# Two phase ends of a one-core attention, mixture-of-experts and ELU kernel: another order of VectorE's work, and joins as whole operations

### Which function is being tuned?

```python
x = attention(q, k, v)                    # 4 x 8 heads x 576 x 64; half of the heads local, half strided
P = exp(x @ w_gate - max); 8 Sinkhorn steps on P
out = zeros(2304, 512)
for e in range(8):                        # w1[e]: 512 x 1024, w2[e]: 1024 x 512
    out += P[:, e:e+1] * (relu(x @ w1[e]) @ w2[e])
h = out @ w_in                            # 512 x 2048
g = where(h > 0, h, exp(min(h, 0)) - 1)   # ELU
y = g @ w_out                             # 2048 x 512
```

### What was edited?

In `change_step` VectorE's operations are put in another order: the split of x block 6 comes after U3 and C22; the evictions of T2, H12 and T4 come earlier among the ELU sums and low halves; C21 and C12 are made earlier; the sum of E11 comes after the evictions of T3 and T2; and the work on block 21 comes last. TensorE's, ScalarE's and SyncE's programs are the same. In `combine` GpSimd does each of the seven joins of a fast phase as one operation on 128 x 2 x 384 elements, where it took four of 192 columns. Nothing is computed otherwise.

```diff
@@ combine (GpSimd)
-                for c in range(2):
-                    for t0 in (0, HTOK // 2):
-                        cut = (slice(None), c, slice(t0, t0 + HTOK // 2))
-                        ins = pool.tensor_tensor(dst[cut], a[cut], b[cut], op)
-                ins.then_inc(combined, 1)
+                pool.tensor_tensor(dst, a, b, op).then_inc(combined, 1)
@@ change_step (VectorE)
                 split_x(PHASE[n], 5)
-                split_x(PHASE[n], 6)
                 evict_seven(u, T_T1)
                 make_u3(n)
                 make_c22(n)
+                split_x(PHASE[n], 6)
                 evict_seven(u, T_T3)
+                make_c21(n)
+                evict_seven(u, T_T2)
                 elu_sum(n, E11, elu[E11][:, :], up_ps(n, W))
-                make_c21(n)
+                make_c12(n)
                 elu_sum(n, E22, c22[:, :], c22[:, :])
-                evict_seven(u, T_T2)
+                evict_seven(u, T_H12)
                 elu_lo(n, H11, elu[E11][:, :])
-                make_c12(n)
+                evict_seven(u, T_T4)
                 elu_sum(n, E21, c21[:, :], c21[:, :])
-                evict_seven(u, T_H12)
                 elu_lo(n, H21, c21[:, :])
-                evict_seven(u, T_T4)
```

### What did one profiled run look like?

One profiled execution on the slowest core, in us unless ns is written; L12 is line 12 of the kernel. 1 busy time (PEld: TensorE's weight loads), 2 busy tenths in 40 slices (PEclk: granted clock), 3 DMA queues, 4 the chain that ended last, 5 costly groups with the idle time before them and its releaser, 6 DMA issues.

```text
span 1979.1 us, 32084 instructions
## 1 busy us (share of the span) xinstructions
PE 1955.5 (99%) x10993; PEld 1852.3 (94%) x10993; DVE 1610.7 (81%) x2402; ACT 808.4 (41%) x1594; POOL 1387.9 (70%) x1538
## 2 busy tenths in 40 slices
PE   8999999999999999999999999999999999999999
PEld 7888988889998999999999999999999999999997
DVE  5779998878887788788888988888888888877766
ACT  5874454333443232223222477322222222356554
POOL 5659989888875778878888889588787777741000
PEclk9999999999999999999999999999999999999999
DMA  8638888988887777778787677677777778645653
GB/s 156 123 103 314 292 296 295 315 302 315 299 305 280 264 252 265 246 260 267 251 272 266 213 272 275 238 258 258 259 252 252 263 247 295 233 159 193 232 192 112
DMA packets 255052, 491.88 MB, mean 249 GB/s; under 512 B 62154, under 2 KB 119916, under 8 KB 247724
## 3 DMA queue, kind: packets, MB, share of 16 engines
q1 hardware_dynamic: 211900, 371.37, 56.7%
q10 hardware_dynamic: 42128, 116.11, 15.7%
q0 software_dynamic: 864, 2.36, 0.5%
HBM read 344.47 MB, written 145.31 MB: 247 GB/s over the span
## 4 chain that ended last, share of the span: by engine, by line
PE 87%; DVE 6%; POOL 2%; issue 2%; ACT 1%; SPq 1%; DMA 0%; DVEq 0%; ACTq 0%; POOLq 0%
PE psum L1169 14%; PE psum L1172 13%; PE psum L1171 13%; PE psum L1268 7%; PE psum L1269 7%; PE psum L1270 7%; PE psum L1250 7%; PE psum L1252 7%; PE psum L1251 7%; PE psum L1091 1%; PE psum L1116 1%; DVE acc L1975 1%; POOL h_op L917 1%; DVE h_op L1901 1%; PE psum L1101 1%
## 5 line engine op out<-in xcount | busy, mean ns | idle before, releaser
L917 POOL TENSOR_TENSOR h_op<-elu_all,h_op 128x384 fp32r<-128x384 f32 x359 | 364.4, 1033 | 117.8 <-ACT h_op L1528 117.8
L1169 PE MATMUL psum<-x_hi_a,w_op 128*128 128x384 f32 x1296 | 438.0, 338 | 2.4 <-DVE c L1919 1.2
L1172 PE MATMUL psum<-x_hi_a,w_op 128*128 128x384 f32 x1296 | 435.9, 336 | 0.0
L1171 PE MATMUL psum<-x_lo_a,w_op 128*128 128x384 f32 x1296 | 435.0, 336 | 0.0
L1528 ACT ACTIVATE h_op<-elu_all 128x384 fp32r<-128x384 f32 x359 | 184.4, 523 | 554.1 <-POOL elu_all L912 210.1
L1840 DVE TENSOR_TENSOR xT<-psum,xT 128x768 f32<-128x768 f32 x248 | 234.7, 950 | 64.5 <-PE psum L1270 60.4
L1250 PE MATMUL psum<-w_op,h_op 128*128 128x512 f32 x672 | 262.5, 391 | 0.8 <-issue 0.6
L1252 PE MATMUL psum<-w_op,h_op 128*128 128x512 f32 x672 | 262.4, 390 | 0.0
L1251 PE MATMUL psum<-w_op,h_op 128*128 128x512 f32 x672 | 261.6, 389 | 0.0
L1169 PEld LDWEIGHTS psum<-x_hi_a,w_op 128*128 128x128 f32 x1296 | 243.4, 188 | 10.2 <-DVE c L1919 3.6
L1171 PEld LDWEIGHTS psum<-x_lo_a,w_op 128*128 128x128 f32 x1296 | 243.4, 188 | 3.6
(11 more groups left out here) (169 smaller groups left out, 4162.5 us busy)
## 6 DMA issues: line engine op xcount, KB each, us to landing
w_op<-kept_w SPq DMA_DIRECT2D x256, 512.0 KB, 4.9
w_op<-kept_w SPq DMA_DIRECT2D x128, 768.0 KB, 5.8
kept_w<-w_op ACTq DMA_DIRECT2D x31, 1792.0 KB, 6.6
w_raw<-in_moe_w_dram SPq DMA_DIRECT2D x64, 512.0 KB, 4.2
w_op<-kept_w SPq DMA_DIRECT2D x16, 1792.0 KB, 7.5
kept_w<-w_op ACTq DMA_DIRECT2D x32, 768.0 KB, 6.0
kept_w<-xT ACTq DMA_DIRECT2D x48, 512.0 KB, 4.3
w_op<-kept_w SPq DMA_DIRECT2D x16, 1024.0 KB, 9.6
```

Source lines behind the costliest of these rows:

```text
L917: pool.tensor_tensor(lo, seven_raw(q), hi.bitcast(f32), ALU.subtract).then_inc(sevens_lo, 1)
L1169: pe.matmul(d, wh[:, w, c, :], xh[:, c, :], start=(first and c == 0), stop=False, skip_group_check=more)
L1171: pe.matmul(d, wh[:, w, c, :], xl[:, c, :], start=False, stop=False, skip_group_check=more)
L1172: mm = pe.matmul(d, wl[:, w, c, :], xh[:, c, :], start=False, stop=(c == 1), skip_group_check=more)
```

### How long did it take before?

| what | before |
|---|---|
| median of 3 runs | 1980.68 us (1978.39 to 1981.14) |
| the profiled execution's own time | 1980.93 us |
| its span in the profile | 1979.1 us |
| TensorE matmuls (PE) busy | 1955.5 us, 99% |
| VectorE (DVE) busy | 1610.7 us, 81% |
| GpSimd (POOL) busy | 1387.9 us, 70% |
| ScalarE (ACT) busy | 808.4 us, 41% |
| chain that ended last | PE 87%, DVE 6%, POOL 2%, issue 2%, ACT 1% |

### Faster or slower?

New time over old: 1.0023, so close to no change.

| what | before | after |
|---|---|---|
| median | 1980.68 us (11 runs) | 1984.70 us (1982.61 to 1987.68, 11 runs) |
| ratio after / before | | 1.0023, 95% interval 1.0015 to 1.0031 |
| span of the profiled execution | 1979.1 us | 1981.1 us |
| VectorE (DVE) busy | 1610.7 us | 1614.9 us |
| GpSimd (POOL) busy | 1387.9 us | 1377.8 us |

The change makes the kernel slower by 0.23%, some 4.6 us. One run of before, at 6865.67 us, is left out of the ratio.

The account below looks back on a forecast made before the run. The prediction took TensorE, busy 99% of the span, to bound the kernel, with the change acting only at the two phase ends. Its sum was 1980.7 - 2 + 0.7 for the clock = 1979.4 us; it predicted 1979.5 us, range 1976.5 to 1982.5.

Parts of the forecast that it names:

- first end, to the first ordinary downward product: First phase end: the product still waits for H21's low half and T4's eviction, so the gain is 0.
- waits of TensorE at the second end: Second phase end: about 2 us gained, because the 2.09 us wait for T2's eviction goes.
- the low clock at both ends, net: Phase ends: the low clock may stay or move to the first end; 0.7 us added to the sum.
- joins: GpSimd's 14 joins: about 0.4 us saved in each, but off the path, so 0.
- the joins lie off the path: 0: GpSimd's joins are work behind VectorE's evictions; about 0.4 us saved in each of 14 counts for 0.
- the waits for U3 and T2 go: Both phase ends: later split removes U3 waits of 1.85 and 0.19 us; earlier eviction removes T2's 0.53 and 2.09 us.
- the first downward product comes within 0.3 us of before at the first end: First phase end: gain 0, with a new TensorE wait of about 2 us in front of that product.
- about 2 us gained at the second end, where the 2.09 us wait goes: Second phase end: earlier eviction of T2 removes TensorE's 2.09 us wait, gaining about 2 us.
- 0.7 us for the clock: Phase ends: allowance added to the sum for a low clock that may stay or move, 0 to 1.7 us either way.
- The strongest case for the other side: Both phase ends: new waits lower the clock and H21 comes a further 1 us late, about 1983 us; slower given 0.06.

Follow-up runs that it names:

- E11: Not a run but a block; the run named after it: new order, four-piece joins, E11's sum back before C21 and T2's eviction; ratio 0.9974 to before.

### Why was the prediction wrong?

The prediction was 1979.5 us, between 1976.5 and 1982.5, with about the same time as the likeliest outcome; measured were 1984.7 us and a ratio of 1.0023 (1.0015 to 1.0031), some 4.6 us longer. Two things made the kernel slower, each shown by a run. A whole join of GpSimd holds VectorE (whole joins alone: 1.0018, 1.0010 to 1.0027). And the sum of E11 comes too late in VectorE's new order, so that TensorE waits at both phase ends for H21's low half, about 3 us at the first (the new order alone: 1.0012, 1.0002 to 1.0022; the same with that one sum put back: 0.9974, 0.9963 to 0.9985).

Term by term, the prediction's sum against the trace after the change (lag of TensorE against before):

| term | predicted | in the trace |
|---|---|---|
| first end, to the first ordinary downward product | 0 | +0.5 us |
| waits of TensorE at the second end | -2 us | +0.2 us |
| the low clock at both ends, net | +0.7 us | +1.7 us |
| joins | 0 | +1.7 us |

**Step "the joins lie off the path: 0": wrong.** It looked at GpSimd's own time, which does fall (a join took four operations of about 0.60 us and now takes one of 1.85 us), and at who waits for the joins, which is nobody. It left out who runs beside them. A VectorE operation with both inputs in SBUF (an ELU sum, a low half) that starts during a join ends only after it: one that started 0.50 us into a join took 1.78 us where it had taken 0.56 us, another 2.21 where it had taken 0.61 us. With joins in two pieces they took 1.21 and 1.41 us, so the length of one GpSimd operation sets this hold. VectorE operations with one input in PSUM are not held: the timeline of VectorE after the change, at the second phase end, under joins that run from 1734.62 to 1736.67, 1736.76 to 1738.80, 1738.88 to 1740.91 and 1740.98 to 1743.02 us,

```profile
1735.60 3.62 DVE L1906 SCALAR_TENSOR_TENSOR h_op<-c,h_op 128x384 fp32r<-128x384 f32 x2 [0.59 <-ACT h_op L1576]
1739.14 0.54 DVE L1915 TENSOR_TENSOR c<-psum,c 128x384 f32<-128x384 f32 x1
1739.61 1.72 DVE L1901 SCALAR_TENSOR_TENSOR c<-c,elu_all 128x384 f32<-128x384 f32 x1
1741.25 0.68 DVE L1967 COPY acc<-psum 128x512 f32<-128x512 f32 x1
```

shows two low halves, of about 0.55 us each where nothing holds them, taking 3.62 us together, and behind them operations from PSUM at their usual 0.54 and 0.68 us. The first of the two is H21's low half, which TensorE waits for. So a join also lengthened the wait at the second phase end (2.8 us with whole joins, 2.1 us with the new order alone), and it made TensorE wait 0.38 and 0.63 us in two later units. The Trainium skill, "SBUF — State Buffer", section "Who interferes with whom", has the rule: a VectorE instruction with two SBUF inputs contends with a GpSimd instruction that reads SBUF, and whichever comes first has the shared interface for its whole instruction. These traces agree with it: 1.78 us beside a join of 1.86 us, 0.54 us for one input in PSUM.

**Step "the waits for U3 and T2 go": right.** TensorE waited 1.85 and 0.19 us for U3 before, and 0.16 us at the first end after; its waits of 0.53 and 2.09 us for T2's eviction are gone.

**Step "the first downward product comes within 0.3 us of before at the first end": nearly right in size, and its cause was right.** It came 0.50 us later. The reason was given in the prediction: the sum of E11 comes late, ScalarE's ELU of block 22 queues behind it, and block 21 behind that. In the trace E11's sum comes 1.1 us later than before (1.4 us was the estimate), and so does block 22's. In front of block 22's sum VectorE has nothing to do for 1.15 us. That idle time stood there before the change too, and the new order did not fill it. With E11's sum put back in front of C21 and T2's eviction it is gone, and TensorE's wait falls from 3.1 to 1.6 us. One reading was off: before the change VectorE was not alone the pace there, since TensorE's last upward matmul ended at 1134.69 us, behind T4's eviction (1134.53 us), and TensorE had no wait in front of the product. Moving the split of x block 6 alone gains nothing (1.0003, 0.9994 to 1.0011), since TensorE then waits 2.2 us for T2's eviction where it had waited 0.53 us.

**Step "about 2 us gained at the second end, where the 2.09 us wait goes": wrong, and the largest miss in the trace.** The prediction saw H21's low half as the next gate at the first end and put nothing in its place at the second. There too a wait for it came, of 2.79 us where the two old ones had been 2.28 us together. With the new order alone it is 2.1 us, so a part of it is the join's hold; with E11's sum put back 0.56 us are left, and 0.28 us in front of T4. The first downward product did come 1.38 us earlier, but only because the old low clock ahead of it was gone (1.61 us); behind the product the clock fell again and cost 1.72 us.

**Step "0.7 us for the clock": too small.** Behind the waits of 3.06 and 2.79 us the clock was partly at 1.2 GHz, and the 18 matmuls there cost 1.61 and 1.72 us more than before. With the 1.61 us of old low clock that went, the net cost in this trace is 1.7 us, the upper end of the prediction's "0 to 1.7 us either way". With E11's sum put back, the waits were 1.63 us or less and the clock stayed full at both ends. What the clock contributes varies from run to run: after waits of about 2 us it fell in some traces (at the second end before the change) and not in others (at the second end with the new order alone). So one trace doesn't size this term, and how much of the timed 4.6 us is the clock stays open.

**The strongest case for the other side** was put at 1983 us: low clock at both ends and H21 late by another microsecond. Its 2.3 us over the time before comes near the 2.45 us that the lags give to the two ends together, and the low clock at both ends did come; the joins, which no case had, add 1.72 us in the units between the ends. The timed costs of the two halves (3.6 and 2.4 us) sum to 6.0 us, above the 4.6 us of the whole, within their intervals of about 1.7 and 2 us either way. How those costs divide among the stretches stays open: the one trace of whole joins alone shows 2.9 us, of which about 2.1 us lie in units with joins, and the one trace of the new order alone, from its shortest run, shows no cost in all.

### What carries over to other kernels?

An engine off the critical path can still hold one that is on it: before GpSimd operations are merged, look which VectorE operations with two SBUF inputs run beside them, and keep a GpSimd operation as short as the hold that VectorE can bear, even if GpSimd's own time rises. Here two pieces for a join were not short enough: each held one VectorE operation for less time, but the next one was held as well, and TensorE lost 1.5 us in the units with joins either way. When an order is changed to remove a wait, ask which operation feeds another engine's chain, and keep that one first: here one ELU sum of 0.54 us, moved ahead of another sum (C21) and an eviction, turned a loss of 0.12% into a gain of 0.26%, each against runs of the kernel before made beside it. Two short waits of TensorE that become one long one may cost more than their sum, since the clock may fall behind it: behind the four waits of 2.8 to 3.1 us it fell each time.

### What did the runs show of the hardware that was not expected?

- A VectorE operation with two SBUF inputs beside a GpSimd operation waits for that one operation and not for GpSimd's whole sequence: 0.56, 1.21 and 1.78 us beside pieces of 192, 384 and 768 columns. The VectorE operation behind it can be held by the next GpSimd operation.
- A VectorE operation can get in between two GpSimd operations that follow each other closely (whole joins less than 0.1 us apart): each of the two low halves in 3.62 us ran after one join.
- GpSimd's price for the pieces is about 0.55 us for a join (4 x 0.60 us against 1.85 us), and more in the busy units: 2.96 us for the four pieces of one join against 1.86 us whole.
- The granted clock behind waits of TensorE of about 2 us is not the same in all traces: at the second end it fell before the change (wait of 2.09 us) and stayed full with the new order alone (2.1 us). Over all phase ends of the eight traces it fell behind five of the nine waits of 1.85 to 2.2 us, behind all four of 2.8 to 3.1 us, and behind none of 1.63 us or less.
